# Two low parts of the first expert's first layer moved ahead of the routing payload on GpSimd

## The chip, the cores and the metric

The kernel runs on one core of one Trainium2 chip. The metric is the device time of one execution in microseconds (us). Before the change the median of three runs is 425.41 us (425.35 to 425.64).

## What is computed

Three layers follow one another on 1536 rows (2 batches of 768) of width 512. Only the last one matters for the change; it is a mixture of 8 experts in which a row goes to one expert. Cut to its core, the reference is:

```python
attn_out = _attn_ref(q, k, v)                       # decayed linear attention, 8 heads of 64
x = reshape(attn_out)                               # (2, 768, 512)
h = np.maximum(x @ w_in, 0.0); conv_out = conv over 3 neighbouring rows of h
x = (h * sigmoid(conv_out)) @ w_out                 # x2 below
logits = x @ w_gate; local_gate = sigmoid(x @ w_local)
# in order of the rows of a batch:
e = argmax(logits[b, s]) if s == 0 or local_gate[b, s] < 0.5 else prev_e
p = softmax(logits[b, s])
out[b, s] = p[e] * (np.maximum(x[b, s] @ w1[e], 0.0) @ w2[e])
```

## The kernel before, in words

**Arithmetic.** Every large product is made in three matmul passes: an operand is split into a high part (a rounded copy, type fp32r) and a low part (the operand minus its high part), and high x low, low x high and high x high are added up. The three passes are the lines L976, L977 and L978 in the helper `three`, whatever the product. An expert's weights have two layers, w=0 (512 x 1024) and w=1 (1024 x 512). Each is held as four pieces of 128 x 1024. ScalarE makes the high part of a piece with a copy (L587, `weights_hi`), which counts up the semaphore `wx_hi[w]`; VectorE (L896) or GpSimd (L431) then makes the low part with a subtraction, each in a helper of its own named `weights_lo`. The raw weights of the first expert lie in `raw_first`. The low part of its first layer is written over the raw piece that it is made from.

**Order of the work.** There is no scheduler: the order on every engine is written out by hand, engine by engine, and semaphores tie the queues together. Each engine takes its instructions in order, so an instruction that waits holds back all behind it.

**The stretch around the change** is the end of the second layer for batch 1, some 168 to 213 us into the span. TensorE makes x2 in tiles of 128 rows (`x2_part`), and between these matmuls it does the small products of the routing, at places written out in the loop: `totals` (L1122), `offsets` (L1127 to L1130), `slots` (L1136 to L1140), `inverse` (L1148). Between them VectorE runs the routing proper, one step after another: a scan that carries the expert's code from row to row (L823), a comparison that makes one-hot rows (L824), a running count over them (a scan, L826), the first and the number of blocks of an expert (L830, L831), its offset (L834), the slot of each row (L836), a small difference (L841), the comparison with the block bounds (`ge`, L857), and further steps up to the tables. `totals` waits for L826 (semaphore `r_tot`), `offsets` for L831 (`r_first`), `slots` for L836 (`r_slotrow`) and for L841 (`r_tab_in`, ahead of L1139).

**GpSimd** has nothing to do from the first layer's last low part until `ge` is there. It waits for it (`r_ge`), makes the payload of the routing (`bk`, L475, and three parts of `pay`, L477 to L480), waits for the tables, issues the gather of the first block's rows (L488), makes piece 3 of the first expert's first layer and piece 0 of its second one (L431), and goes on with the gathers of the next blocks (L500, L444), with more low parts between them.

**VectorE**, when the tables are done (L886), makes pieces 0, 1 and 2 of the first expert's first layer (L896), then the low part of the first block's rows (L937). TensorE's first expert product (`first_w1`) waits for the low parts of the first layer from both engines (`w1_lo_pool`, `w1_lo_dve`) and for the rows. Behind it TensorE turns the second block's rows (L1226), which need the gather of L500.

**ScalarE** copies the first expert's high parts of layer 0 behind the exponential of the routing (L618), and x2's tiles from PSUM (L628, and L665 for the last tile in two halves).

Of the kernel before, what the change touches and what calls it, by code (L numbers as in the profile page):

```python
# [111 lines left out]
def build(nc, qkv, w_in, conv_w, w_out, w_out_t, w_gl, w_exp, decay_c, const_c, first_c, out):  # L112
# [91 lines left out]
    with ctx:  # L204
# [104 lines left out]
        def is_last(e):  # L309
            return isinstance(e, int) and e == E - 1  # L310

        def raw_of(w, e, slot):

            if isinstance(e, int) and e == 0:
                return raw_first[w]
            return raw_w1[slot] if w == 0 else raw_w1[0] if is_last(e) else raw_w2
# [77 lines left out]
        def _(pool):  # L394
# [30 lines left out]
            def weights_lo(w, e, slot, pieces):  # L425

                for n in pieces:
                    c = slice(4096 * w + 1024 * n, 4096 * w + 1024 * n + 1024)
                    pool.wait_ge(wx_hi[w], 4 * e + n + 1)
                    raw = raw_of(w, e, slot)[:, 1024 * n:1024 * n + 1024]  # L430
                    ins = nc.gpsimd.tensor_tensor(wx[:, slot, 1, c], raw, wx[:, slot, 0, c].bitcast(F32),  # L431
                                                  ALU.subtract)
                    if w == 1:
                        ins.then_inc(w2_last_lo_pool if is_last(e) else w2_lo, 1)
                    elif n == pieces[-1]:
                        ins.then_inc(w1_lo_pool, 1)
# [34 lines left out]
            def wide(a):  # L471
                return a.unsqueeze(2).to_broadcast([P, TT, NG])

            pool.wait_ge(r_ge, 1)
            nc.gpsimd.tensor_tensor(bk[:], ge[:, :, 0:NG], ge[:, :, 1:NG + 1], ALU.subtract).then_inc(r_bk, 1)  # L475
            pool.wait_ge(r_bk, 1)
# [5 lines left out]
            for j in range(3):  # L482
# [5 lines left out]
            nc.gpsimd.indirect_dma_start(  # L488
                xg[:], None, x2_early, bass.IndirectOffsetOnAxis(gnow[:, 0:1], 0),
                bounds_check=T - 2 * P - 1, oob_is_err=False).then_inc(gathered, 16)  # L490
            weights_lo(0, 0, 0, (3,))
            weights_lo(1, 0, 0, (0,))
            pool.wait_ge(gathered, 16)
            pool.wait_ge(xg_free, 2)
# [198 lines left out]
        def _(dve):  # L693
# [196 lines left out]
            def weights_lo(w, e, slot, pieces, more=False):  # L890

                for n in pieces:
                    c = slice(4096 * w + 1024 * n, 4096 * w + 1024 * n + 1024)
                    dve.wait_ge(wx_hi[w], 4 * e + n + 1)
                    raw = raw_of(w, e, slot)[:, 1024 * n:1024 * n + 1024]
                    ins = nc.vector.tensor_tensor(wx[:, slot, 1, c], raw, wx[:, slot, 0, c].bitcast(F32),  # L896
                                                  ALU.subtract)
                    if w == 1:
                        ins.then_inc(w2_last_lo if is_last(e) else w2_lo, 1)
                    elif n == pieces[-1] and not more:  # L900
                        ins.then_inc(w1_lo_dve, 1)
# [27 lines left out]
                return last  # L929

            dve.wait_ge(tables, 1)
            weights_lo(0, 0, 0, (0, 1, 2))
            for n in range(2):
                if n == 1:
                    weights_lo(1, 0, 0, (3,))
# [428 lines left out]
```

## Time and profile before

| what | value |
|---|---|
| median of three runs | 425.41 us (425.35 to 425.64) |
| the profiled execution, its own time | 425.42 us |
| its span, first to last instruction | 423.7 us |
| busy: TensorE matmul / VectorE / ScalarE / GpSimd | 409.9 / 220.1 / 196.2 / 150.8 us |
| mean granted TensorE clock | 0.997 |

Times in the rows count from the start of the span; the 1.7 us between span and time lie outside it. PE is TensorE's matmul, PEld its weight load, DVE is VectorE, ACT is ScalarE, POOL is GpSimd. A row of a timeline gives the start, the duration, the engine and line, what is written and read, and the shape; in brackets stands the engine's idle time before it and what ended it. An instruction's duration runs from its start to its end, so time in which it was started and held up is inside it. Ends of matmuls are modelled, and each runs into the next.

### The profile page before, as it was taken

To read this page: it belongs to the slowest core of one execution; us is meant where nothing else is said; L and a number is where in the kernel's file an instruction comes from. 1 tells how busy PE (TensorE), PEld (TensorE's weight loads), DVE (VectorE), ACT (ScalarE), POOL (GpSimd) and SP (SyncE) were. 2 spreads that over 40 slices of the span, in tenths; PEclk is the share of its full clock that TensorE was granted. 3 is DMA by queue.
4 is the path that set the end of the run, shared out by engine and by line. 5 is a ranking of instruction groups with operands and counts; after the bars stand their busy time and mean duration, and the time that the engine had idled before them with its cause. 6 is when DMAs were issued, how large, how long until landed. Compare 5 with 4: busy or idle time off the path is not lost.

```text
span 423.7 us, 7234 instructions
## 1 busy us (share of the span) xinstructions
PE 409.9 (97%) x2636; PEld 346.6 (82%) x2638; DVE 220.1 (52%) x290; ACT 196.2 (46%) x276; POOL 150.8 (36%) x125
## 2 busy tenths in 40 slices
PE   7999999999999999999799999999999999999992
PEld 3888799888889987779678888888888888888872
DVE  4888649881004878487385422118542361725440
ACT  2344678670215765560627422219751471926450
POOL 3354781000000000026473622125882273563761
PEclk9999999999999999999999999999999999999998
DMA  8999800000520009551159490110579108357100
GB/s 294 408 412 414 367 1 2 0 2 0 200 99 2 0 2 379 215 200 62 39 220 418 139 389 25 50 51 25 189 276 415 61 31 318 132 207 280 36 27 15
DMA packets 16154, 67.77 MB, mean 160 GB/s; under 512 B 2623, under 2 KB 4159, under 8 KB 11776
## 3 DMA queue, kind: packets, MB, share of 16 engines
q1 hardware_dynamic: 12928, 58.88, 35.1%
q0 software_dynamic: 2912, 8.13, 5.8%
q8 instruction: 17, 0.28, 0.3%
q10 hardware_dynamic: 288, 0.41, 0.3%
q14 instruction: 9, 0.07, 0.0%
HBM read 58.49 MB, written 10.22 MB: 162 GB/s over the span
## 4 chain that ended last, share of the span: by engine, by line
PE 93%; DMA 3%; DVE 1%; ACT 1%; issue 1%; POOL 0%; ACTq 0%; POOLq 0%; DVEq 0%
PE ps L976 25%; PE ps L978 25%; PE ps L977 25%; PE ps L1276 3%; PE ps L1006 3%; PE ps L1027 3%; PE ps L1024 2%; PE ps L1226 2%; PE ps L990 1%; PE ps L1074 1%; DMA kv<-qkv 1%; DMA xg<-x_rows,gnow 1%; DMA x_rows<-x2n 1%; PE ps L1083 1%; PE ps L1052 0%
## 5 line engine op out<-in xcount | busy, mean ns | idle before, releaser
L431 POOL TENSOR_TENSOR wx<-raw_w,wx 128x1024 fp32r<-128x1024 f32 x21 | 53.6, 2565 | 14.7 <-ACT wx L587 14.6
L976 PE MATMUL ps<-wx,xT 128*128 128x512 f32 x136 | 54.7, 402 | 1.2 <-DVE xT L905 0.9
L587 ACT CAST wx<-raw_w 128x1024 fp32r<-128x1024 f32 x56 | 54.8, 1057 | 2.1 <-issue 1.3
L976 PE MATMUL ps<-wx,hT 128*128 128x512 f32 x136 | 54.6, 402 | 0.2 <-DVE hT L913 0.2
L978 PE MATMUL ps<-wx,xT 128*128 128x512 f32 x136 | 53.1, 391 | 0.0
L978 PE MATMUL ps<-wx,hT 128*128 128x512 f32 x136 | 53.1, 391 | 0.0
L977 PE MATMUL ps<-wx,xT 128*128 128x512 f32 x136 | 53.0, 389 | 0.0
L977 PE MATMUL ps<-wx,hT 128*128 128x512 f32 x136 | 52.9, 389 | 0.0
L896 DVE TENSOR_TENSOR wx<-raw_w,wx 128x1024 fp32r<-128x1024 f32 x35 | 45.8, 1355 | 4.6 <-ACT wx L587 3.9
L649 ACT CAST hT<-ps 128x512 fp32r<-128x512 f32 x34 | 18.3, 590 | 57.1 <-PE ps L1276 57.1
L475 POOL TENSOR_TENSOR bk<-ge 128x240 f32<-128x240 f32 x1 | 0.6, 586 | 121.6 <-DVE ge L857 121.6
L976 PE MATMUL ps<-x,win 128*128 128x384 f32 x128 | 43.2, 337 | 0.0
L978 PE MATMUL ps<-x,win 128*128 128x384 f32 x128 | 42.8, 334 | 0.0
L977 PE MATMUL ps<-x,win 128*128 128x384 f32 x128 | 42.8, 334 | 0.0
L905 DVE TENSOR_TENSOR xT<-ps,xT 128x512 fp32r<-128x512 f32 x17 | 11.7, 691 | 57.6 <-ACT xT L642 57.6
L919 DVE TENSOR_SCALAR os<-ps,pslot 128x512 f32<-128x512 f32 x17 | 12.8, 750 | 55.2 <-PE ps L978 50.2
L637 ACT ACTIVATE hs<-ps 128x512 f32<-128x512 f32 x34 | 20.1, 598 | 45.5 <-PE ps L978 43.4
L976 PE MATMUL ps<-wout,hg 128*128 128x512 f32 (+1 forms) x104 | 40.1, 386 | 0.0
L977 PE MATMUL ps<-wout,hg 128*128 128x512 f32 (+1 forms) x104 | 38.9, 374 | 0.0
L978 PE MATMUL ps<-wout,hg 128*128 128x512 f32 (+1 forms) x104 | 38.9, 374 | 0.0
L764 DVE SCALAR_TENSOR_TENSOR cv<-hpad,cvw,cv 128x768 f32<-128x768 f32 x16 | 18.3, 1145 | 39.4 <-ACT cv L603 39.3
L454 POOL DMA_INDIRECT out<-os,snow x16 | 17.2, 1073 | 40.6 <-DVE os L919 29.9
(166 smaller groups left out, 807.7 us busy)
## 6 DMA issues: line engine op xcount, KB each, us to landing
raw_w<-w_exp SPq DMA_DIRECT2D x28, 1024.0 KB, 7.5
qk<-qkv SPq DMA_DIRECT2D x7, 768.0 KB, 9.6
raw_first<-w_exp SPq DMA_DIRECT2D x4, 1024.0 KB, 7.8
kv<-qkv SPq DMA_DIRECT2D x4, 768.0 KB, 11.3
x_rows<-x2n SPq DMA_DIRECT2D x11, 256.0 KB, 2.4
kv<-qkv SPq DMA_DIRECT2D x7, 384.0 KB, 9.8
x_early<-x2n SPq DMA_DIRECT2D x10, 256.0 KB, 2.1
win_raw<-w_in SPq DMA_DIRECT2D x4, 512.0 KB, 12.1
```

Of the source, the lines that this page charges most:

```text
L431: ins = nc.gpsimd.tensor_tensor(wx[:, slot, 1, c], raw, wx[:, slot, 0, c].bitcast(F32), ALU.subtract)
L454: nc.gpsimd.indirect_dma_start(out_rows, bass.IndirectOffsetOnAxis(snow[:, 0:1], 0), os_[:], None, bounds_check=T - 1, oob_is_err=False).t ...
L587: nc.scalar.copy(wx[:, slot, 0, c], raw).then_inc(wx_hi[w], 1)
L637: nc.scalar.activation(hs[:, 512 * a:512 * a + 512], psP1[:, 512 * a:512 * a + 512], ACT.Relu).then_inc(h_done, 1)
L649: nc.scalar.copy(hT[:, 0, 4 * a:4 * a + 4, :].rearrange("p k t -> p (k t)"), psHT[:, 512 * a:512 * a + 512]).then_inc(hT_hi, 1)
L764: nc.vector.scalar_tensor_tensor(c[:], hp[:, 0:S], cvw[:, f, 0:1], c[:], ALU.mult, ALU.add).then_inc(tap0, 1)
L896: ins = nc.vector.tensor_tensor(wx[:, slot, 1, c], raw, wx[:, slot, 0, c].bitcast(F32), ALU.subtract)
L919: nc.vector.tensor_scalar(os_[:], psO, pslot[:, bass.ds(g, 1)], None, ALU.mult).then_inc(done, 1)
L976: mm(o, lh, rl, start=first, stop=False)
L977: mm(o, ll, rh, start=False, stop=False)
L978: return mm(o, lh, rh, start=False, stop=last)
L1006: last = mm(psS[g][:, h, P * c:P * c + P], qk[j][r, 1, cs], qk[j][r, 0, cs], start=True, stop=True)
```

## The change

Piece 2 of the first expert's first layer goes from VectorE to GpSimd. Pieces 2 and 3 are made by GpSimd ahead of its wait for `ge`, and no longer (piece 3) behind the issue of the first gather. VectorE keeps pieces 0 and 1 at their place. The number of subtractions, their shapes and the semaphores that they count up stay the same.

```diff
             def wide(a):
                 return a.unsqueeze(2).to_broadcast([P, TT, NG])
 
+            weights_lo(0, 0, 0, (2, 3))
             pool.wait_ge(r_ge, 1)
             nc.gpsimd.tensor_tensor(bk[:], ge[:, :, 0:NG], ge[:, :, 1:NG + 1], ALU.subtract).then_inc(r_bk, 1)
             pool.wait_ge(r_bk, 1)
...
             nc.gpsimd.indirect_dma_start(
                 xg[:], None, x2_early, bass.IndirectOffsetOnAxis(gnow[:, 0:1], 0),
                 bounds_check=T - 2 * P - 1, oob_is_err=False).then_inc(gathered, 16)
-            weights_lo(0, 0, 0, (3,))
             weights_lo(1, 0, 0, (0,))
...
             dve.wait_ge(tables, 1)
-            weights_lo(0, 0, 0, (0, 1, 2))
+            weights_lo(0, 0, 0, (0, 1))
```

## Rows read from the trace of the kernel before

**Rows 1.** The page: busy time by engine; the chain that ended last, by engine

```profile
PE 409.9 (97%) x2636; PEld 346.6 (82%) x2638; DVE 220.1 (52%) x290; ACT 196.2 (46%) x276; POOL 150.8 (36%) x125
PE 93%; DMA 3%; DVE 1%; ACT 1%; issue 1%; POOL 0%; ACTq 0%; POOLq 0%; DVEq 0%
```

**Rows 2.** Busy times in one stretch: PE, PEld, DVE, ACT, POOL (instructions), clock, DMA share, GB/s

```profile
212.00:400.00 188.00, 187.15 (x914) 156.15 (x915) 84.52 (x95) 86.95 (x126) 90.16 (x80) 1.00 0.48 183
```

**Rows 3.** Who waited for whom, 170 to 215 us: in total, times, longest

```profile
POOL bk L475 <- DVE ge L857: 121.6, 1, 121.6
...
POOL xg L500 <- DMA x_rows<-x2n: 4.9, 1, 4.9
...
PE ps L1226 <- DMA xg<-x_rows,gnow: 1.8, 1, 1.8
```

**Rows 4.** Timeline: ScalarE's copy of piece 2; a later copy and the GpSimd piece it released

```profile
178.85 1.05 ACT L587 CAST wx<-raw_first 128x1024 fp32r<-128x1024 f32 x1
...
228.88 1.05 ACT L587 CAST wx<-raw_w 128x1024 fp32r<-128x1024 f32 x1
...
230.03 2.86 POOL L431 TENSOR_TENSOR wx<-raw_w,wx 128x1024 fp32r<-128x1024 f32 x1 [2.42 <-ACT wx L587]
```

**Rows 5.** Timeline of VectorE, 179 to 185 us: the routing

```profile
179.57 0.61 DVE L824 TENSOR_SCALAR keep_r<-code_r,con 16x768 f32<-16x768 f32 x1
180.22 1.75 DVE L826 TENSOR_TENSOR_SCAN code_r<-con,keep_r 16x768 f32<-16x768 f32 x1
...
182.44 0.21 DVE L831 TENSOR_SCALAR_CACHE_REDUCE small<-con,small 16x12 f32<-16x12 f32 x1
...
183.51 1.00 DVE L836 SCALAR_TENSOR_TENSOR slot_r<-code_r,small,keep_r 16x768 fp32r<-16x768 f32 x1
...
184.62 0.15 DVE L841 TENSOR_TENSOR small<-small 8x1 f32<-8x1 f32 x1
```

**Rows 6.** Timeline of TensorE, 182 to 186 us: the routing's products among x2's

```profile
182.02 0.20 PE L1122 MATMUL ps<-code_r,con 16*16 16x1 f32 x2
...
183.04 0.20 PE L1127 MATMUL ps<-small,con 16*16 16x1 f32 x2
...
184.85 0.83 PE L1136 MATMUL ps<-idr,slot_r 16*128 16x16 f32 x6
185.61 0.19 PE L1139 MATMUL ps<-con,small 8*1 8x8 f32 x2
```

**Rows 7.** Timeline, VectorE and GpSimd side by side, 58 to 63 us

```profile
58.90 1.07 DVE L764 SCALAR_TENSOR_TENSOR cv<-hpad,cvw,cv 128x768 f32<-128x768 f32 x1 [1.54 <-ACT cv L603]
...
60.01 3.04 DVE L767 SCALAR_TENSOR_TENSOR cv<-hpad,cvw,cv 128x768 f32<-128x768 f32 x1
59.12 3.12 POOL L404 TENSOR_TENSOR wout<-wout_raw,wout 128x1024 fp32r<-128x1024 f32 x1
...
62.21 3.11 POOL L404 TENSOR_TENSOR wout<-wout_raw,wout 128x1024 fp32r<-128x1024 f32 x1
```

**Rows 8.** Timeline, a scan that reads PSUM beside a GpSimd subtraction, 44 to 47 us

```profile
44.24 0.80 DVE L713 TENSOR_TENSOR_SCAN state<-gpow,ps 64x320 f32<-64x320 f32 x1
44.16 2.38 POOL L404 TENSOR_TENSOR win<-win_raw,win 128x1024 fp32r<-128x1024 f32 x1 [0.92 <-ACT win L564]
```

**Rows 9.** Timeline, the low parts of both engines, 195 to 219 us

```profile
195.76 3.48 DVE L896 TENSOR_TENSOR wx<-raw_first,wx 128x1024 fp32r<-128x1024 f32 x1
...
213.58 5.51 DVE L896 TENSOR_TENSOR wx<-raw_w,wx 128x1024 fp32r<-128x1024 f32 x1
213.24 2.42 POOL L431 TENSOR_TENSOR wx<-raw_first,wx 128x1024 fp32r<-128x1024 f32 x1
...
215.60 2.40 POOL L431 TENSOR_TENSOR wx<-raw_w,wx 128x1024 fp32r<-128x1024 f32 x1
```

**Rows 10.** Timeline of VectorE at the first block's rows

```profile
201.91 0.42 DVE L937 TENSOR_TENSOR xT<-ps,xT 128x256 fp32r<-128x256 f32 x1 [2.68 <-ACT xT L667]
```

**Rows 11.** Busy times at the end of the span, columns as in rows 2

```profile
416.00:418.00 2.00, 0.07 (x1) 0.00 (x0) 0.75 (x1) 0.00 (x0) 0.22 (x2) 1.00 0.00 0
```

## The prediction

> **What bounds the kernel now.** I read the page first: TensorE is busy for 409.9 of 423.7 us, and 93% of the chain that ended last is TensorE [rows 1]. Then the busy times by stretch: from 212 to 400 us TensorE works 187.15 of 188 us [rows 2]. So the end is set by TensorE's queue. An edit elsewhere counts for what it does to TensorE's waits, and a wait added there comes out at the end in full, since there is almost no idle time behind it to swallow it. Then the waits near the change [rows 3]. The reader is to see two things. GpSimd stood idle for 121.6 us until `ge` came: this is the hole that the change fills. And TensorE's own wait there, 1.8 us before L1226, is for the gather of L500, which in turn waits (GpSimd, 4.9 us) for the rows that are stored from TensorE's last x2 tile. No low part of a weight is in that chain.
>
> **What the change removes.** VectorE loses piece 2, the row of 3.48 us at 195.76 [rows 9]. Its next work is L937, before which it stood idle for 2.68 us waiting for ScalarE [rows 10]; the time freed lengthens that wait. GpSimd loses piece 3 behind the first gather, 2.4 us, ahead of L500's 4.9 us of waiting [rows 3]. Both removals are worth nothing: their cover is other waits that stay. Nothing is late on TensorE for want of these pieces.
>
> **What it adds.** Two subtractions on GpSimd, ahead of `ge`. No DMA moves, SP's queue is not touched, and behind them in GpSimd's queue stand the payload and the first gather. They need ScalarE's copies of pieces 2 and 3. The copy of piece 2 ends at 178.85 + 1.05 = 179.90. A GpSimd piece starts 0.10 us behind such a copy (228.88 + 1.05 = 229.93, start 230.03) [rows 4]. So the first one starts at 180.00. Two of 2.4 us each are over at about 184.8, ahead of `ge` at 186.8: by GpSimd's own rows they cost nothing.
>
> **What lies beside them.** VectorE does the routing at that time, and the trace shows that some of its instructions can't run beside a GpSimd subtraction. L764, a two-input instruction, takes 1.07 us alone, 58.90 to 59.97. GpSimd's subtraction started at 59.12 in its course and took 3.12 us, up to 62.24, which is 2.27 us from VectorE's end. L767, of the same shape as L764, started at 60.01 and took 3.04 us, up to 63.05, which is 0.81 us behind GpSimd's end [rows 7]. One waits out the other; a held instruction then ends 1.07 - 0.81 = 0.26 us earlier than its full duration would say. On the other hand a scan that takes one input from PSUM ran in its usual 0.80 us beside GpSimd [rows 8]. The scan L826 reads both inputs from SBUF (`con` and `keep_r`), and so does L836 [rows 5]; no row shows such a scan beside GpSimd, so its price lies between nothing (as L713) and all of GpSimd's time. I take it as held, because in its operands it is like L767. The Trainium skill (SBUF — State Buffer, section on the two physically separate sides) has this as an exclusive lock on a port pair that is held for a whole instruction, by a VectorE instruction in a two-port mode or with two SBUF inputs. It counts by inputs and names no exception for a scan, and no run here shows that yet.
>
> **The sum**, in order of time:
> - L824 runs 179.57 to 180.18 [rows 5]. It makes 768 elements in 0.61 us where the two-input L836 takes 1.00 for as many, so it reads faster than one element a step and I take it for a holder of the port too. GpSimd's first piece then gets through from 180.18 to 180.18 + 2.27 = 182.45. If L824 holds nothing, GpSimd is in at 180.00, also ahead of the scan.
> - L826 starts at 180.22, is held to 182.45 and ends at 182.45 + 1.75 - 0.26 = 183.94, not 181.97: 1.97 us late. L1122 started 0.05 us behind it at 182.02 [rows 6]; TensorE had no slack, waits, and all its work is 1.97 us late.
> - GpSimd's second piece is queued from 182.4. Who is in first, it or the scan? At 62.24 VectorE, queued already, came in ahead of GpSimd's next piece: that one started at 62.21 and took 3.11, not 2.4 [rows 7]; at 195.76 VectorE's piece ended after one GpSimd piece, 3.48 us [rows 9]. At 213.58 it was otherwise: VectorE was held through two pieces and took 5.51 us [rows 9]. At 60.01 VectorE came 0.04 us after GpSimd had got the port at 59.97; at 213.58 it came 0.34 us after GpSimd's start. The scan comes 0.04 us after 180.18, so I take the turn-about: second piece 183.94 to 186.21.
> - L834 reads PSUM and isn't held. L836 would start at 183.51 + 1.97 = 185.48, is held to 186.21 and ends at 186.21 + 1.00 - 0.26 = 186.95, in place of 184.51: 2.44 us late. Behind it L1136 starts at 187.00, in place of 184.85 (there it had 0.29 us of slack: it could have started at 184.51 + 0.05 [rows 5, 6]). TensorE is 2.15 us late.
> - From 186.21 GpSimd is free, `ge` comes 2.2 us later than before, at about 189, and payload, tables, gather and experts all follow at their old distances. The wait of 1.8 us before L1226 hangs on TensorE's own x2, so it takes nothing of this back.
>
> Sum: 425.42 + 2.15 = 427.6 us, made against the profiled execution, whose time is the median (425.41) to 0.01. 0.2% is 0.85 us, about what a measurement of this kernel can tell from no change. TensorE's clock doesn't enter: it was at its full 2.4 GHz level (1.00) in the last microseconds of work and still so at 418, two us after the last matmul [rows 11], and the new waits are some 2 us each.
>
> **The rivals.**
> - *The small reduction L831 is held as well.* It reads one tensor of 16x12 from SBUF; if it works in a two-port mode, it can't run before 186.21. It then ends at about 186.35 in place of 182.66 (0.21 + 0.01 behind its start), and L1127 starts at about 186.4 in place of 183.04: 3.3 us, 428.7. For it: it is a tensor-scalar form like L824. Against: it also accumulates, and its 12 elements show no rate.
> - *No turn-about.* Both pieces run through and the scan waits for both, as at 213.58: the second ends 2.34 us behind the first, at 184.79, the scan at 184.79 + 1.49 = 186.28, 4.3 us late. Nothing is held afterwards. 429.7.
> - *The scan comes first.* If GpSimd's start is over 0.2 us slower than the 0.10 of rows 4, L826 runs at its time; the pieces then fall on L836 and on L841 (two inputs from SBUF). First piece 181.97 to 184.24; L836 ends 184.24 + 0.74 = 184.98; second piece to 187.25; L841 ends at about 187.4, and L1139 behind it at 187.45 in place of 185.61: 1.8 us, 427.3.
> - *The hole is free (not slower).* Its place is L826 at 180.22: if a scan with 16 partitions, whose first input is one column read over and over, can run beside GpSimd as L713 did, and L836 alone is held or neither is, TensorE's slack decides. GpSimd would be through at 184.8; L836, held from 183.51 to 184.8, would end at 185.5, 1.0 us late, 0.7 after slack; with neither held the time is 425.4. The point from which it is no change is one at which L836 is late by under 0.29 + 0.85 us. Against it speak the operands.
> - *Faster.* VectorE's release could only touch the first expert product, which stood 0.3 us for L937; but L937 itself waits for ScalarE. 0.3 us at most, under 0.1%.
>
> **How the numbers follow.** Turn-about as summed (427.6): 0.48. L831 held too (428.7): 0.14. No turn-about (429.7): 0.17. Scan first (427.3): 0.06. Free, or only L836 (425.4 to 426.1): 0.11. Faster: 0.02. The last 0.02 is for something dearer. Slower by over 0.2% holds for the first four and the last, 0.87; same 0.11; faster 0.02. The range leaves out the free case and the dearer one: from 426.9 (the cheapest of the held cases less 0.4 for releases and slack) to 430.0 (no turn-about plus 0.3).
>
> **What the profile would show.** Right: GpSimd's L431 twice from 180.0, ahead of L475, the second one of some 3.7 us; L826 some 3.7 us long in place of 1.75; L836 about 1.4 in place of 1.00; TensorE waits of about 2 us before L1122, for VectorE's L826, and 0.2 before L1136; everything from L1148 on 2.15 us later at unchanged distances, and VectorE idle for about 6 us before L937. L831 of over 1.5 us long means the second case; L826 of over 5.5 us the third. Wrong: L826 still 1.75 us long beside GpSimd's pieces; or TensorE's lateness swallowed by a shorter wait before L1226.

## The result and the profile after

The change makes the kernel slower: 430.9 us median of four executions (427.93 to 433.42) against 425.38 (425.34 to 425.64) on the same chip, a ratio of 1.0119 (95% interval 1.0088 to 1.015). The direction was forecast, the size was not: 427.6 was predicted, within 426.9 to 430.0. The spread of 5.5 us is new on this chip, and the times go with the mean granted TensorE clock: 427.93 at 0.996, 429.87 at 0.986, 431.94 at 0.984, 433.42 at 0.981. In the table further on an execution over 1.5% above the fastest of its kernel (434.71 of `twice`, 433.83 of `half_filled`) counts in the median and the range and not in the ratio. The profiled execution is the one of 431.94 us, with a span of 430.2.

First the page of the changed kernel, busy times by engine, the clock in 40 slices of the span, and the chain that ended last:

```profile
PE 415.3 (97%) x2637; PEld 350.3 (81%) x2638; DVE 218.8 (51%) x289; ACT 196.7 (46%) x276; POOL 153.6 (36%) x126
...
PEclk9999999999999999959999999999999999999998
...
PE 91%; DMA 3%; DVE 2%; SPq 1%; issue 1%; ACT 0%; POOL 0%; POOLq 0%; DVEq 0%; ACTq 0%
```

Against [rows 1] TensorE is busy for 5.4 us more with the same products, and one slice in the middle, the 18th, has the clock at 5. The timelines of VectorE, GpSimd and TensorE in the changed kernel show how it comes to that; they answer to [rows 5, 6]:

```profile
179.75 0.61 DVE L824 TENSOR_SCALAR keep_r<-code_r,con 16x768 f32<-16x768 f32 x1
180.39 3.83 DVE L826 TENSOR_TENSOR_SCAN code_r<-con,keep_r 16x768 f32<-16x768 f32 x1
...
184.71 0.21 DVE L831 TENSOR_SCALAR_CACHE_REDUCE small<-con,small 16x12 f32<-16x12 f32 x1
...
186.48 1.01 DVE L836 SCALAR_TENSOR_TENSOR slot_r<-code_r,small,keep_r 16x768 fp32r<-16x768 f32 x1
...
180.15 2.47 POOL L431 TENSOR_TENSOR wx<-raw_first,wx 128x1024 fp32r<-128x1024 f32 x1 [114.70 <-ACT wx L587]
...
182.57 3.83 POOL L431 TENSOR_TENSOR wx<-raw_first,wx 128x1024 fp32r<-128x1024 f32 x1
...
184.28 0.21 PE L1122 MATMUL ps<-code_r,con 16*16 16x1 f32 x2 [2.11 <-DVE code_r L826]
...
186.00 0.21 PE L1127 MATMUL ps<-small,con 16*16 16x1 f32 x2
...
187.26 0.63 PE L978 MATMUL ps<-wout,hg 128*128 128x512 f32 x1
187.69 0.63 PE L976 MATMUL ps<-wout,hg 128*128 128x512 f32 x1
...
189.10 1.45 PE L1136 MATMUL ps<-idr,slot_r 16*128 16x16 f32 x6
...
198.00 1.20 PE L1148 MATMUL ps<-pay,rhot 128*128 128x60 f32 x10
```

Up to 184.3 this is the forecast nearly to the tenth: the first GpSimd piece starts beside L824, the scan L826 takes 3.83 us in place of 1.75, the second piece waits for it in turn, and TensorE stands for 2.11 us before L1122. Behind it comes what was not forecast: x2's products start 0.43 us apart (187.26, 187.69), and no longer 0.23 us. The busy times in four stretches (columns as in rows 2) say why:

```profile
168.00:184.20 16.20, 14.17 (x84) 11.09 (x82) 8.26 (x14) 9.32 (x12) 4.05 (x2) 1.00 0.56 228
184.20:194.40 10.20, 10.12 (x36) 7.53 (x37) 5.90 (x24) 2.63 (x4) 4.46 (x5) 0.50 0.24 88
194.40:212.00 17.60, 17.30 (x118) 15.82 (x117) 7.66 (x19) 2.49 (x6) 4.60 (x5) 1.00 0.22 75
```

For 10.2 us behind the wait TensorE runs at 0.50, its 1.2 GHz level. It was busy all that time, with 36 products in 10.2 us where the kernel before made 66 in the 11.2 us from 182.0 to 193.2.

The same row of L1148 in the kernel before:

```profile
191.35 1.42 PE L1148 MATMUL ps<-pay,rhot 128*128 128x60 f32 x12
```

From one point of TensorE's queue to the next, before and after: from its last L1083 to L1122 10.56 and 12.65 us; from there to L1136 2.83 and 4.82; from there to L1148 6.50 and 8.89; from there to the end of the span 232.31 and 232.2. So 2.1 us come from the wait, 4.4 from the next two stretches, in which the clock was low up to 194.4, nothing from all that follows; the start of the span adds 0.2. Sum 6.5 us, the difference of the spans (430.2 - 423.7).

### The profile page after: what moved, and what is told of

It is laid out like the page before. It is cut to its first block, busy times and chain, and to the rows that moved or that the text cites. A ratio compares the mean times of both kernels' runs of the same rounds, so it can differ in the third digit from the quotient of the medians.

```text
span 430.2 us, 7235 instructions
## 1 busy us (share of the span) xinstructions
PE 415.3 (97%) x2637; PEld 350.3 (81%) x2638; DVE 218.8 (51%) x289; ACT 196.7 (46%) x276; POOL 153.6 (36%) x126
## 4 chain that ended last, share of the span: by engine, by line
PE 91%; DMA 3%; DVE 2%; SPq 1%; issue 1%; ACT 0%; POOL 0%; POOLq 0%; DVEq 0%; ACTq 0%
PE ps L976 25%; PE ps L978 24%; PE ps L977 24%; PE ps L1276 3%; PE ps L1006 3%; PE ps L1027 3%; PE ps L1024 2%; DMA kv<-qkv 2%; PE ps L1226 2%; PE ps L1074 1%; PE ps L990 1%; DVE code_r L826 1%; DMA xg<-x_rows,gnow 1%; DMA x_rows<-x2n 1%; PE ps L1083 1%
## 5 line engine op out<-in xcount | busy, mean ns | idle before, releaser
L431 POOL TENSOR_TENSOR wx<-raw_first,wx 128x1024 fp32r<-128x1024 f32 x5 | 13.4, 2697 | 114.7 <-ACT wx L587 114.7
L976 PE MATMUL ps<-wout,hg 128*128 128x512 f32 (+1 forms) x104 | 41.7, 401 | 0.0
L977 PE MATMUL ps<-wout,hg 128*128 128x512 f32 (+1 forms) x104 | 40.4, 388 | 0.0
L978 PE MATMUL ps<-wout,hg 128*128 128x512 f32 (+1 forms) x104 | 40.2, 387 | 0.0
## 6 DMA issues: line engine op xcount, KB each, us to landing
kv<-qkv SPq DMA_DIRECT2D x4, 768.0 KB, 11.2
```

The costliest lines, as they stand in the source:

```text
L976: mm(o, lh, rl, start=first, stop=False)
L977: mm(o, ll, rh, start=False, stop=False)
L978: return mm(o, lh, rh, start=False, stop=last)
```

## The experiments

Theories were to be told apart at two places. For the routing: the port that VectorE and GpSimd share (P), against GpSimd's work being dear there for any other reason, such as the second piece (S). For the clock: TensorE's idle wait brings it down (W; the expectations of the first four runs write P+C for the port and then the clock), against the other engines' work or the lock doing it (D), or GpSimd's pieces beside VectorE being needed for it (L). "The lock" is VectorE and GpSimd waiting each other out. The kernels ran on three chips, with the kernel before on each. A difference of under 0.3% is not told from nothing on these chips, whose executions of the kernel before spread by 1.6 to 3.7 us.

| kernel | us, median (lowest to highest) | before on that chip | ratio, 95% interval |
|---|---|---|---|
| again | 430.64 (429.35 to 432.55) | 426.44 | 1.011 (1.0082 to 1.0138) |
| piece2 | 429.68 (427.9 to 431.63) | 426.44 | 1.0077 (1.0053 to 1.0101) |
| piece3 | 426.21 (425.79 to 427.35) | 426.44 | 1.0003 (0.9993 to 1.0014) |
| filled | 428.2 (427.66 to 428.76) | 426.44 | 1.0049 (1.0034 to 1.0065) |
| twice | 430.05 (427.51 to 434.71) | 425.62 | 1.007 (1.0035 to 1.0105) |
| twice_filled | 427.17 (426.63 to 428.19) | 425.62 | 1.0034 (1.0017 to 1.005) |
| half_filled | 427.18 (426.88 to 433.83) | 425.62 | 1.0034 (1.0014 to 1.0053) |
| early | 425.62 (425.21 to 427.13) | 425.62 | 0.9996 (0.998 to 1.0012) |
| ones_psum | 426.3 (425.49 to 427.12) | 425.77 | 1.0002 (0.9983 to 1.0021) |
| twice_short | 428.74 (427.9 to 430.5) | 425.77 | 1.0073 (1.0055 to 1.0091) |
| thrice | 432.31 (430.62 to 434.11) | 425.77 | 1.0165 (1.0138 to 1.0192) |
| gather_filled | 425.46 (424.61 to 426.34) | 425.77 | 0.9989 (0.9975 to 1.0003) |

**again**, the changed kernel as it is.

> The changed kernel, unaltered, for more executions of it. Theory P+C (port, then clock): the lock costs some 2.4 us in every execution, and TensorE's wait of 2.1 us before L1122 lets the clock fall to its 1.2 GHz level for a time that differs from one execution to the next: times spread from 427.9 to 434, and each goes with its mean granted clock (0.996 near 428, 0.98 near 433). Rival P (port alone, the spread being a disturbance of that one chip): 427.8 to 428.2 in all executions, clock 0.996.

Slow and spread on a second chip as well, clocks of 0.982 (432.5) to 0.992 (429.4 and 429.8). In this trace the low clock lasts 6.8 us, and it begins 1.7 us after TensorE's wait is over (L1122 started at 185.24):

```profile
184.50:187.00 2.50, 1.76 (x13) 1.25 (x14) 1.46 (x6) 2.50 (x3) 2.50 (x1) 1.00 1.02 379
187.00:193.80 6.80, 6.80 (x24) 5.14 (x23) 5.06 (x18) 0.54 (x2) 2.17 (x5) 0.50 0.09 30
```

**piece2** and **piece3**, one piece of the two ahead of the payload.

```diff
-            weights_lo(0, 0, 0, (2, 3))
+            weights_lo(0, 0, 0, (2,), True)
...
+            weights_lo(0, 0, 0, (3,))
             weights_lo(1, 0, 0, (0,))
```

The `True` leaves the layer's count (`w1_lo_pool`) to piece 3, which is back behind the first gather.

> Only piece 2 stays ahead of the routing's payload; piece 3 is back behind the first gather. P+C: L826 is held as in the changed kernel (3.8 us long, TensorE waits 2.1 us before L1122), L836 runs at once in 1.0 us. 2.0 us late where the clock stays (427.4), 428 to 433 where it falls; the spread stays, since the wait stays. Rival S (the second piece is what holds the routing and brings the clock down): 425.4 to 426.5, little spread.

```diff
-            weights_lo(0, 0, 0, (2, 3))
+            weights_lo(0, 0, 0, (3,))
...
-            weights_lo(0, 0, 0, (0, 1))
+            weights_lo(0, 0, 0, (0, 1, 2))
```

> Only piece 3 is ahead of the payload, piece 2 is VectorE's again. It is released by ScalarE's last copy at 180.85, inside the scan L826. P+C: L826 keeps its 1.75 us, the GpSimd piece is held until 182 and ends at 184.3; L836 waits for it from 183.5 and ends some 0.5 us late, 0.2 to 0.3 of it on TensorE: 425.6 to 425.8, no fall of the clock at that place, spread under 0.5 us. Rival S: as dear as the whole change, 427 or more.

VectorE in `piece3`, and its GpSimd piece:

```profile
180.61 1.75 DVE L826 TENSOR_TENSOR_SCAN code_r<-con,keep_r 16x768 f32<-16x768 f32 x1
...
183.90 1.46 DVE L836 SCALAR_TENSOR_TENSOR slot_r<-code_r,small,keep_r 16x768 fp32r<-16x768 f32 x1
...
181.32 3.23 POOL L431 TENSOR_TENSOR wx<-raw_first,wx 128x1024 fp32r<-128x1024 f32 x1 [115.67 <-ACT wx L587]
```

The piece that comes 0.7 us into the scan waits for it, and L836 waits for the piece: 0.46 us more, of which 0.17 reach L1136. That can't be measured (1.0003). The piece that comes 0.2 us ahead of the scan costs what the whole change does, as far as the spread lets one tell (1.0077 against 1.011, with intervals that overlap): `piece2` has the 2.1 us wait, the low clock for 6.8 us, and L836 in 1.01 us. So S falls. What sets the two apart is who is first at the port.

**filled**, the changed kernel with TensorE kept busy in its wait. Nine products on zeros are added, which no result uses (the trace has a record of eight).

```diff
             def totals():
+                pe.wait_ge(r_keep, 1)
+                warm_up(9, bank(2))
                 pe.wait_ge(r_tot, 1)
```

> The changed kernel with nine 16-bit products of 512 columns on zeros put into TensorE's queue ahead of its wait for L826, some 1.9 us of work in the place of the idle wait; the lock stays as it is. P+C: L826 is still 3.8 us long, TensorE is busy in the wait, the clock stays at 1.00 there: 427.6 to 428.1 in every execution, mean clock 0.996 to 0.997. Rival D (the fall comes from what the other engines draw when both pieces run beside the products, or from the lock, and not from TensorE's idleness): the spread up to 433 stays.

TensorE around the same place, and the busy times of the stretch that ran at 0.50 in `again`:

```profile
182.82 1.89 PE L969 MATMUL ps<-warm 128*128 128x512 bf16 x8
184.85 0.20 PE L1124 MATMUL ps<-code_r,con 16*16 16x1 f32 x2
...
187.00:193.80 6.80, 6.70 (x36) 5.34 (x35) 6.42 (x21) 0.59 (x1) 2.64 (x4) 1.00 0.22 81
...
186.34 1.45 DVE L836 SCALAR_TENSOR_TENSOR slot_r<-code_r,small,keep_r 16x768 fp32r<-16x768 f32 x1
```

L1124 (L1122 before) comes 12.64 us behind L1083, as in the changed kernel: the lock costs what it did. But the clock stays in this trace, and the kernel is 2.4 us faster than `again` on the same chip (428.20 against 430.64), with no execution in common. The GpSimd pieces, the lock and the lateness are all still there, so D falls. The times go a little past the forecast 427.6 to 428.1, and one execution (428.76) has a mean clock of 0.991; no trace shows why.

**twice** and **twice_filled**, the other half of the proof: a wait without GpSimd.

```diff
+            step(v.tensor_tensor_scan(cum_r[:], con[0:BE, C_ONE:C_ONE + 1].to_broadcast([BE, S]), hot_r[:], 0.0,
+                                      ALU.mult, ALU.add))
+            step(v.tensor_reduce(mx, lg[:, :, 0:E], AX_X, ALU.max))
             v.tensor_tensor_scan(cum_r[:], con[0:BE, C_ONE:C_ONE + 1].to_broadcast([BE, S]), hot_r[:], 0.0,
                                  ALU.mult, ALU.add).then_inc(r_tot, 1)
```

`twice_filled` has these lines and the two of `filled`.

> The kernel before, with no GpSimd piece moved, in which VectorE makes the running count L826 twice over (the same values into the same place) with one short reduction between: 1.75 + 0.25 and the gaps of 0.03, some 2.1 us more ahead of L1122. Theory W (TensorE's wait alone brings the clock down): TensorE waits 2.0 to 2.1 us before L1122 as in the changed kernel; the clock falls to the 1.2 GHz level after it, times 428 to 433 with the same spread. Rival L (the fall needs GpSimd's pieces beside VectorE): 2.1 us more than before and steady, 427.6 to 428.5, mean clock 0.997.

> The same, and nine 16-bit products of 512 columns in TensorE's queue ahead of the wait. W: the clock stays, 2.1 us more than before, 427.6 to 428.5, steady. L: the same as without the products.

`twice`, who waited, and the stretch behind; then the same stretch in `twice_filled`:

```profile
PE ps L1125 <- DVE code_r L829: 2.1, 1, 2.1
...
186.00:192.80 6.80, 6.80 (x23) 5.22 (x22) 4.52 (x18) 0.45 (x2) 1.58 (x3) 0.50 0.10 37
```

```profile
186.00:192.80 6.80, 6.80 (x37) 5.46 (x36) 6.14 (x20) 0.86 (x2) 2.64 (x4) 1.00 0.29 106
```

The low clock comes with no GpSimd instruction in the hole at all, and goes when TensorE's wait is filled: 430.05 against 427.17 us. W holds and L falls. The Trainium skill (TensorE: Matmul & The Clock Gate, section on what is actually happening) has the clock gate set by how busy TensorE has been recently. The four traces agree with that: `again` and `twice` have the idle wait and the low clock, `filled` and `twice_filled` neither.

`twice_filled` is below its forecast of 427.6 to 428.5. Its executions lie in two groups, six at 426.63 to 426.91 us and six at 427.44 to 428.19; the section on why the prediction was wrong has a difference of 0.7 us between traces that would fit.

**half_filled**, four products in the place of nine.

```diff
-                warm_up(9, bank(2))
+                warm_up(4, bank(2))
```

> The changed kernel with four such products, 0.85 us of the wait of 2.1 us. What is left is an idle wait of 1.2 to 1.3 us. W, if length decides: shorter than the wait of 1.8 us before L1226 that left the clock at 1.00, so the clock stays: 427.6 to 428.8, steady. If any idle time at that place brings the clock down: 429 to 433 as in the changed kernel.

An idle wait of 1.2 us is left, and the trace has the clock at 1.00 to the end of the work. Ten of twelve executions have a mean clock of 0.994 or more; one took 433.83 us at 0.981. Whether that one had the fall is open, so a short wait is safer, and not shown to be safe. The median, 427.18, is a little below the forecast 427.6.

**twice_short** and **thrice**, the length of the wait (`twice` without the reduction; with another scan in its place).

```diff
             step(v.tensor_tensor_scan(cum_r[:], con[0:BE, C_ONE:C_ONE + 1].to_broadcast([BE, S]), hot_r[:], 0.0,
                                       ALU.mult, ALU.add))
-            step(v.tensor_reduce(mx, lg[:, :, 0:E], AX_X, ALU.max))
```

> The kernel before with L826 made twice and nothing between: TensorE waits 1.8 us before L1122. If the length of an idle wait alone decided, this one would leave the clock alone as the wait of 1.8 us before L1226 does in all traces: 427.2 to 427.8, steady. If the fall also comes after 1.8 us at this place: the median over 428 and a spread of some us.

> L826 made three times: TensorE waits 3.6 us before L1122. The wait itself costs 3.5 us (428.9). If a longer wait brings the clock down for longer, 2 to 6 us come on top of it in nearly every execution, 431 to 436. If the time of the fall doesn't grow with the wait: 431 to 433. If the clock stays (the wait after the last product at the end of the kernel left it at 1.00 for 5 us): 428.9.

```profile
PE ps L1228 <- DMA xg<-x_rows,gnow: 1.9, 1, 1.9
PE ps L1124 <- DVE code_r L828: 1.8, 1, 1.8
...
185.70:192.50 6.80, 6.80 (x24) 5.15 (x23) 4.63 (x18) 0.84 (x2) 1.75 (x4) 0.50 0.14 49
...
212.00:222.00 10.00, 7.28 (x38) 5.72 (x37) 5.35 (x5) 4.92 (x8) 8.29 (x6) 1.00 0.19 54
```

```profile
PE ps L1126 <- DVE code_r L830: 3.6, 1, 3.6
...
187.00:190.40 3.40, 3.40 (x10) 2.36 (x10) 1.92 (x7) 0.00 (x0) 0.00 (x0) 0.51 0.00 0
```

Length alone doesn't decide. In `twice_short` (first fence) the wait of 1.8 us before L1124 is followed by 6.8 us at the low clock, and the wait of 1.9 us before L1228 (which starts at 215.53) in the same execution by none. In `thrice` the wait is twice as long and the low clock lasts half as long, 3.4 us, in this execution (430.62, its fastest). Over its six executions the median is 3.4 us above the 428.9 that the wait alone was to give; four lie in the expected 431 to 436, two just under it (430.62 and 430.87).

**ones_psum**, the test of the port: one operand of the scan moved to PSUM, GpSimd's pieces where the change has them.

```diff
             dve.wait_ge(r_keep, 1)
+            ones = bank(2)[0:BE, 500:501]
+            step(v.memset(ones, 1.0))
...
-            v.tensor_tensor_scan(cum_r[:], con[0:BE, C_ONE:C_ONE + 1].to_broadcast([BE, S]), hot_r[:], 0.0,
+            v.tensor_tensor_scan(cum_r[:], ones.to_broadcast([BE, S]), hot_r[:], 0.0,
```

> The changed kernel, both GpSimd pieces at their place, but the scan L826 reads its column of ones from PSUM and not from SBUF (a small memset puts it there behind the wait for keep_r), so it has one SBUF input. Port theory: L826 keeps its 1.75 us beside the GpSimd piece, TensorE has no wait before L1122 and no fall of the clock there; the second piece runs on at once, to about 184.9, and L836 waits for it from 183.5: 0.6 to 0.8 us late on TensorE, 426.0 to 426.5 against 425.4 to 425.7, steady. Rival (any scan, or any work of that length, is slowed beside GpSimd): L826 still near 3.8 us, 428 to 433.

```profile
180.62 1.75 DVE L828 TENSOR_TENSOR_SCAN code_r<-ps,keep_r 16x768 f32<-16x768 f32 x1
...
183.91 2.10 DVE L838 SCALAR_TENSOR_TENSOR slot_r<-code_r,small,keep_r 16x768 fp32r<-16x768 f32 x1
...
180.39 2.46 POOL L431 TENSOR_TENSOR wx<-raw_first,wx 128x1024 fp32r<-128x1024 f32 x1 [114.68 <-ACT wx L587]
```

The same scan, at the same time beside the same GpSimd piece, takes 1.75 us and not 3.83. The two-input L838 (L836 before) still waits out the second piece, 2.10 us. It is the scan's second SBUF input that counts. The Trainium skill (SBUF — State Buffer, section on who interferes with whom) says so of any VectorE instruction with two SBUF inputs beside a GpSimd instruction that reads SBUF; the scan is no exception. In the trace TensorE stands for 0.8 us before the six products that need L838 (L1138, L1136 before), as forecast; the times (1.0002) don't tell that from nothing.

**early**, the pieces in a part of the hole where nothing can collide.

```diff
+            pool.wait_ge(r_shift, 1)
             weights_lo(0, 0, 0, (2, 3))
...
                 if b == B - 1:
+                    act.wait_ge(hp_done, B * KF)
+                    weights_hi(0, 0, 0)
                     act.wait_ge(r_keeps, 1)
```

(The two added lines of ScalarE are taken away behind the exponential.)

> The changed kernel with the two GpSimd pieces still earlier: ScalarE makes the first expert's high parts of layer 0 ahead of its copy L616, in the time in which it waited for TensorE, and GpSimd starts when VectorE has done L819 (semaphore r_shift, 174.1). Port theory: the pieces lie at 174.1 to 178.9, beside L823 only, which reads PSUM and keeps its 1.74 us; L824, L826 and L836 run at their old times; no new wait of TensorE: the time of the kernel before within 0.3 us, no gain since no low part was in TensorE's way. Rival (GpSimd's work there costs in itself): over 1 us slower.

```profile
174.66 4.74 POOL L431 TENSOR_TENSOR wx<-raw_first,wx 128x1024 fp32r<-128x1024 f32 x2 [108.89 <-DVE ex L820]
...
178.32 1.74 DVE L824 TENSOR_TENSOR_SCAN code_r<-keep_r,ps 16x768 f32<-16x768 f32 x1 [3.74 <-PE ps L1109]
180.10 0.61 DVE L825 TENSOR_SCALAR keep_r<-code_r,con 16x768 f32<-16x768 f32 x1
180.75 1.75 DVE L827 TENSOR_TENSOR_SCAN code_r<-con,keep_r 16x768 f32<-16x768 f32 x1
```

Both pieces are done at 179.40, ahead of L825, and the routing has its old durations. 0.9996: moving the work is free here, and brings nothing, since no low part was in TensorE's way.

**gather_filled**, the kernel before with its own 1.8 us wait filled.

```diff
             first_w1()
+            warm_up(7, bank(5))
             turn_x(1)
```

> The kernel before with seven 16-bit products of 512 columns on zeros ahead of L1226, 1.5 of its idle 1.8 us. If that wait brings the clock down in some executions of the kernel before, those go: the same fastest time as before (425.3 to 425.6), fewer executions over 426 than the kernel before has on the same chip, 0 to 0.2% faster in the mean. If the wait never matters: no difference.

0.9989 with an interval that reaches to 1.0003: not told from no change. Of 23 executions of the kernel before on that chip, eight had a mean clock under 0.9925 and four took over 428 us; of the twelve of `gather_filled` none did either. That fits a fall behind the wait before L1226 in some executions, but no trace here caught one. It is weak evidence: `ones_psum`, which keeps that wait (1.7 us in its trace), has one of twelve under 0.9925 on the same chip and none over 428. It is the only version that may beat the kernel before; it wasn't shown to.

## Why the prediction was wrong

- *What bounds the kernel*: right. The 232 us behind L1148 passed the lateness on in full in the profiled execution. But the prediction's "takes nothing of this back" doesn't hold everywhere. From L1148 to TensorE's last product it is 224.2 to 224.5 us in ten traces, that of the kernel before (224.34) and that of the result among them, and 223.6 in four (`again`, `filled`, `half_filled`, `gather_filled`), in which GpSimd waits 3.5 to 4.1 us for the stored rows ahead of L500 and not 4.6 to 6.2. `again` is the changed kernel itself, so this 0.7 us differs from one execution to another, for a reason not tried.
- *The removals, worth nothing*: right. VectorE stood idle for 6.1 us before L937 in place of 2.7, as said, and TensorE's wait before L1226 stayed at 1.8 us. From the changed kernel's profiled execution:

```profile
208.56 0.42 DVE L937 TENSOR_TENSOR xT<-ps,xT 128x256 fp32r<-128x256 f32 x1 [6.07 <-ACT xT L667]
...
PE ps L1226 <- DMA xg<-x_rows,gnow: 1.8, 1, 1.8
```

- *The port*: right in kind and size. L826 3.83 us long (forecast 1.75 + 1.97 = 3.72), TensorE's wait 2.11 (forecast 2), the turn-about as at 60.01, L831 not held (0.21 us). L824 was taken for a holder of the port; the GpSimd piece that starts beside it takes 2.47 us and the two of `early` 2.37 each, which agrees with that and is too little to show it. `ones_psum` shows the second SBUF input to be the cause, which the prediction had only argued. L836 was held in `filled` (1.45 us) and `again` (1.44), as summed; in the profiled execution the slower TensorE brought it so late that GpSimd was through. In `filled`, where the lock stands alone, L1122 is 2.08 us and L1136 another 0.17 us late: 2.25 for the 2.15 of the sum.
- *"TensorE's clock doesn't enter"*: this step failed. It was put on the row for 416 to 418 us [rows 11], clock 1.00 two microseconds after the last product, and on the new waits being of 2 us each. The row was read as proof that such a wait is harmless. It shows only that the clock hadn't fallen by then. In the kernel before it fell at 421.1, 5.0 us after the last product, and the last slice's 8 in the page stands for it; in `ones_psum` it fell 2.8 us after the last product. Behind the added wait it fell with TensorE at work again, 1.6 us (`twice`) to 2.0 (`piece2`) after the end of a wait of some 2 us. In the profiled execution it fell as the wait ended, and the low clock cost 4.4 us, twice the wait. The end of the kernel before:

```profile
420.00:421.00 1.00, 0.00 (x0) 0.00 (x0) 0.00 (x0) 0.00 (x0) 0.00 (x0) 1.00 0.00 0
421.00:424.00 3.00, 0.00 (x0) 0.00 (x0) 0.00 (x0) 0.00 (x0) 0.00 (x0) 0.52 0.00 0
```

- *The wait before L1226 as a second witness*: the same mistake. It is 1.8 us long and has 1.00 around it, but a wait of that length in another place (`twice_short`) was followed by 6.8 us at 0.50.
- *The range*: 430.0 at the top took in no fall of the clock at all. With the lock and no fall (`filled`, 428.2) the time lies in it; with the fall it lies 1 to 5 us above that, another value in every execution. One of the four executions of the result, 427.93 us at 0.996, lies in the range: by its time and clock it had the lock and no fall.

## What to carry to other kernels

An idle engine is not a free one: before a subtraction is put into GpSimd's hole, list what VectorE runs there with two SBUF inputs, and who on TensorE waits for it. A wait on TensorE of some 2 us must be priced twice, with its length and with the low clock that may follow it. Here the second part was 4.4 us in the profiled execution, 2.4 us by the medians of `again` and `filled`, and nothing in the execution of 427.93 us; nine products on zeros took it away. When the times of a new version spread more than the old ones on the same chip, read the granted clock of each before anything else.

## What the runs showed of the hardware

- The clock's fall came late: 1.7 us after the wait's end in `again` and `twice_short`, 1.6 in `twice`, 2.0 in `piece2`, 1.4 in `thrice`, and at its end in the profiled execution of the changed kernel (184.2).
- It then stayed low for 3.4, 6.8 or 10.2 us in these traces, while TensorE was busy without a gap. Its length didn't follow that of the wait: 3.4 us behind a wait of 3.6, 6.8 behind one of 1.8, 6.8, 6.8, 6.8 and 10.2 behind four of 2.1. Why one execution of the same kernel has more of it than another was not tried.
- A scan with both inputs in SBUF takes 3.83 us beside a GpSimd subtraction that started ahead of it, and 1.75 with one input in PSUM (`ones_psum`). The 12-element L831, which also accumulates, isn't held (0.21 us).
- At the same shape the products of x2 start 0.23 us apart at the full clock and 0.43 at the low one.
